# The down products of an MLP, moved as two halves of 256 columns instead of one of 512

**Trace summary.** One profiled execution on the slowest core, in us unless ns is written; L12 is line 12 of the kernel. 1 busy time (PEld: TensorE's weight loads), 2 busy tenths in 40 slices (PEclk: granted clock), 3 DMA queues, 4 the chain that ended last, 5 costly groups with the idle time before them and its releaser, 6 DMA issues.

```text
span 522.9 us, 9208 instructions
## 1 busy us (share of the span) xinstructions
PE 512.6 (98%) x3344; PEld 444.9 (85%) x3345; DVE 274.9 (53%) x741; ACT 218.4 (42%) x510; POOL 50.0 (10%) x105
## 2 busy tenths in 40 slices
PE   8999999989999999999999999999999999999997
PEld 4777888756999999998999999999989999899995
DVE  5788877857651555567666343333343333433332
ACT  4788777710441444467344233222242222422222
POOL 6000000002111111120200003000022000010000
PEclk9999999998999999999999999999999999999999
DMA  8399788730696499999420002100012000010001
GB/s 212 106 328 325 253 281 269 276 124 25 200 338 231 170 356 348 365 355 351 158 82 0 1 0 68 55 1 0 1 40 81 1 0 0 0 61 0 1 0 61
DMA packets 40685, 72.24 MB, mean 138 GB/s; under 512 B 4036, under 2 KB 10436, under 8 KB 40644
## 3 DMA queue, kind: packets, MB, share of 16 engines
q1 hardware_dynamic: 35746, 61.35, 34.0%
q0 software_dynamic: 2400, 7.87, 4.7%
q10 hardware_dynamic: 2498, 2.51, 1.4%
HBM read 57.56 MB, written 14.16 MB: 137 GB/s over the span
## 4 chain that ended last, share of the span: by engine, by line
PE 96%; DVE 2%; issue 1%; ACT 1%; DVEq 0%; POOL 0%; POOLq 0%
PE ps_out L1715 25%; PE ps_g L1378 25%; PE ps_h L1640 12%; PE ps_y L1378 10%; PE ps_qk L1399 4%; PE ps_turn L1429 4%; PE ps_pv L1463 4%; PE ps_pv L1444 2%; PE ps_pv L1477 1%; PE ps_pv L1442 1%; PE ps_x L1580 1%; PE ps_pv L1404 1%; PE ps_x L1678 1%; PE ps_turn L1434 1%; PE ps_h L1557 1%
## 5 line engine op out<-in xcount | busy, mean ns | idle before, releaser
L1378 PE MATMUL ps_g<-x_hi,w_hi 128*128 128x384 f32 x252 | 85.0, 337 | 0.0
L1352 DVE TENSOR_SCALAR g_raw<-g_raw 128x384 f32<-128x384 f32 x64 | 23.1, 361 | 117.3 <-ACT g_raw L947 113.3
L1378 PE MATMUL ps_g<-x_lo,w_hi 128*128 128x384 f32 x252 | 84.7, 336 | 0.0
L1378 PE MATMUL ps_g<-x_hi,w_lo 128*128 128x384 f32 x252 | 84.6, 336 | 0.0
L947 ACT ACTIVATE g_raw<-ps_g 128x384 f32<-128x384 f32 x64 | 31.5, 492 | 125.6 <-PE ps_g L1378 122.9
L1715 PE MATMUL ps_out<-w_hi,g_hi 128*128 128x512 f32 x192 | 75.4, 393 | 0.2
L1715 PE MATMUL ps_out<-w_hi,g_lo 128*128 128x512 f32 x192 | 75.4, 393 | 0.0
L1715 PE MATMUL ps_out<-w_lo,g_hi 128*128 128x512 f32 x192 | 75.4, 392 | 0.0
L1640 PEld LDWEIGHTS ps_h<-xg_t,up_w 128*128 128x128 f32 x576 | 65.6, 192 | 1.6 <-ACT xg_t L890 0.9
L1640 PE MATMUL ps_h<-xg_t,up_w 128*128 128x128 f32 x576 | 65.9, 275 | 0.7 <-ACT xg_t L890 0.7
L951 ACT ACTIVATE g_hi<-g_raw 128x384 fp32r<-128x384 f32 x64 | 33.7, 526 | 62.2 <-DVE g_raw L1355 62.2
(11 more groups left out here) (197 smaller groups left out, 733.9 us busy)
## 6 DMA issues: line engine op xcount, KB each, us to landing
raw<-in_moe_w SPq DMA_DIRECT2D x16, 1024.0 KB
up_w<-in_moe_w SPq DMA_DIRECT2D x16, 1024.0 KB, 10.1
raw<-in_moe_w_in SPq DMA_DIRECT2D x4, 1024.0 KB
raw<-in_moe_w_out SPq DMA_DIRECT2D x4, 1024.0 KB
rows<-zeros SPq DMA_DIRECT2D x2, 1792.0 KB, 11.2
v_pair<-in_v SPq DMA_DIRECT2D x8, 384.0 KB, 5.7
rows<-x_tok SPq DMA_DIRECT2D x6, 512.0 KB, 7.7
k_pair<-in_k SPq DMA_DIRECT2D x7, 432.0 KB, 4.4
```

The costliest lines, as they stand in the source:

```text
L1352: dve.tensor_scalar(g_raw[f % GB][:], g_raw[f % GB][:], 1.0, 1.0, ALU.min, ALU.subtract).then_inc(g_min_done, 1)
L1378: last = pe.matmul(to, w, x, start=start and m == 0, stop=stop and m == 2)
```

**Old kernel.**

| | us |
|---|---|
| three runs | 525.47, 523.68, 524.78 |
| median | 524.78 |
| span of the profiled execution (first to last instruction; no other time is given for it) | 522.9 |
| PE (matmul) busy | 512.6 (98%) |
| PEld (weight load, overlaps PE) busy | 444.9 (85%) |
| DVE (VectorE) busy | 274.9 (53%) |
| ACT (ScalarE) busy | 218.4 (42%) |

**Task.**

```python
def _moe2_ref(x, w_in, w_out):
    h = x @ w_in                                  # up:   1536 x 512  @ 512 x 2048
    g = np.where(h > 0.0, h, np.exp(np.minimum(h, 0.0)) - 1.0)
    return (g @ w_out).astype(np.float32)         # down: 1536 x 2048 @ 2048 x 512

def reference(**kwargs):
    ...
    x = _moe_ref(x=x, **moe_kwargs)
    return _moe2_ref(x=x, **moe2_kwargs)
```

**Modification.** In `down`, the helper `product` makes two matmuls with the same stationary tile, one for the first 256 columns and one for the last 256, into the two halves of the same bank. The first of them alone carries the `start` flag of the bank; the second of them is what the callers attach their semaphore to.

```diff
                 def product(i, act, weight, done=False):
-                    return pe.matmul(ps_out[i][:], act[f % GB][:, i * P:(i + 1) * P], weight,
-                                     start=(f == 0 and act is g_hi and weight is high), stop=(f == FT - 1 and done))
+                    for cols in (slice(0, D // 2), slice(D // 2, D)):
+                        last = pe.matmul(ps_out[i][:, cols], act[f % GB][:, i * P:(i + 1) * P], weight[:, cols],
+                                         start=(f == 0 and act is g_hi and weight is high and cols.start == 0),
+                                         stop=(f == FT - 1 and done), skip_group_check=True)
+                    return last
```

**Predicted.** TensorE's own stream was taken as the bound where the change acts; 576 added matmuls at a fixed 13 to 19 ns each, loads otherwise hidden, add 7.5 to 11 us to 524.8 us: 534 us, range 529 to 547.

**Outcome.** Change in run time: +0.8%.

The changed kernel takes 528.94 us (median of 5 runs, 527.7 to 529.73) against 524.78 us (5 runs, 523.68 to 525.61): a ratio of 1.008, 95% interval 1.0066 to 1.0094. It is slower by 4.2 us, less than half of the 9.2 us that were forecast. The profiled execution took 529.73 us, with a span of 527.9 us.

A forecast was written before the change was run, and what follows sets the result against it.

The forecast's parts named there:

- by way of the stream of matmuls: Down products in the MLP: TensorE's own stream is the bound, so any added product cost goes straight into the end.
- the fixed price of a matmul: Down products: each added matmul costs a fixed 13 to 19 ns beyond its columns, 7.5 to 11 us over 576.
- The 226 ns: Distance between starts of undivided 512-column down products, from 423.98 less 422.17 over 8; two halves were put at 242 ns.
- The question whether the load still hides: Behind 256 columns, about 107 ns, a load that can follow another within 109 ns was called just enough.
- an upward range: Down halves: if load and columns don't quite fit and a half takes 135 ns, the time is 550 us.
- The strongest way to the other side: Second halves: fixed cost belongs to a weight change, so they add nothing; time stays 524.8 us (within 0.3%: 0.08).

**Why the prediction was only half right.**

**That it would be slower, and by way of the stream of matmuls: right.** TensorE was said to be the bound of the MLP with nothing idle before its products. The span from the first to the last down product grew from 266.2 to 270.5 us, idle time before the products is 0.1 us in all, and the median grew by 4.2 us, from 524.78 to 528.94 us.

**The main cause: a weight load of 128 columns hides behind 512 moved columns, and not quite behind 256.** Each half has a load of its own, and pays about 3 ns for it. It was shown by kernels with 64 stationary columns instead of 128, that is with a shorter load. Divided, that took the span of the down products from 270.5 to 267.1 us, and a half from 118.9 to 116.1 ns. Undivided, it gained nothing: 267.0 us where it had been 266.2 us with the full load. So the split costs 4.3 us with the full load, and with the short one 0.1 us against the undivided kernel with the same short load, or 0.9 us against the kernel before. (The whole kernels with short loads took 524.81 us divided and 524.65 us undivided.)

How long a load takes is an estimate. The recorded loads, 189 ns for 128 columns and 134 ns for 64, make 0.86 ns per column, so 128 columns are about 110 ns of work. The Trainium skill ("TensorE: Matmul & The Clock Gate", section "LDWEIGHTS (loading the stationary operand)") gives P / 1.2 ns for P stationary columns, by which 128 are an estimated 107 ns. The slope of this case, 110 ns, is near to that. Products of 128 moved columns with loads of 128, elsewhere in the kernel before, follow each other every 112 ns:

```profile
141.13 7.14 PE ps_h L1640 x64
```

So a load takes about as long as 256 columns, which stream in 114 to 117 ns, depending on the step, when the load is short. By these figures it should still just fit; it costs 1.4 to 4.8 ns a half all the same, and why so close a fit is not a free one is not shown.

**The step that failed: the fixed price of a matmul, taken as 13 to 19 ns for each one added.** The prediction took 174.5 ns for 384 columns and 226 ns for 512, charged the columns at about one per cycle of 2.4 GHz, called what was left a fixed price that a second matmul pays again, and put the load at nothing in its sum. The split cost 7.1 ns for each product, and hardly any of that is a price of the matmul as such. The MLP's steps come in two kinds, in groups of four. With short loads two matmuls of 256 columns take 228.2 ns in one kind and 233.8 ns in the other, where one matmul of 512 with its load hidden takes 226.9 and 233.0 ns. By this comparison a second matmul as such adds about 1 ns. The columns are dearer than was assumed: 230.7 / 512 and 174.7 / 384 with full loads, and 116.1 / 256 with short ones, all make 0.45 ns per column, where one column per cycle of 2.4 GHz would make 0.417. The granted clock was 1.00 of full speed in these stretches, so the clock is not the reason. The Trainium skill ("TensorE: Matmul & The Clock Gate", section "Back-to-back issue gap") has N / 2.4 + 2.5 ns as the isolated gap of a matmul of N moved columns at 2.4 GHz, about 216 ns for 512. In the stream of this case it is 227 to 233 ns, and the measurement decides.

**A second fault in the same term: one step was taken for all.** The 226 ns came from one step of 9 products. Half of the steps ran at 227 ns and half at 233 ns (2.04 and 2.10 us for 9), with a mean of 230.7 ns. With that mean, a line through 384 and 512 columns rises by 56.0 ns for 128 columns and leaves 6.7 ns; it puts a half at 118.7 ns (118.9 measured) and the cost at 6.7 ns for each product, 3.9 us in all, or 528.6 us. So such a line would have hit the time, with a remainder that it calls the matmul's and that goes, for the most part, when the load is made shorter. That the kernel became slower, as forecast, was therefore in part luck: the price had the right sign under the wrong name.

**The question whether the load still hides: the right question, answered "just enough".** It was answered by 109 ns for products of 128 columns with their loads, from a share of 12% of the chain; unrounded that is 112 ns. Beside 107 ns for 256 columns neither figure is "enough", but the sum charged the load nothing, and the guard was an upward range, with a half at 135 ns and 550 us. The load falls short by about 3 ns for each half and not by 14. The range therefore leaned the wrong way: its lower end, 529 us, lay just above the measured 528.94 us.

**The strongest way to the other side, that a second half with the same weights adds nothing: wrong.** Second halves start 118.2 ns after the first, first halves 119.2 ns after a second. Each matmul has its own recorded load, 1,152 of them, whether or not the stationary tile is the same.

**Not settled.** With 64 stationary columns not only the load is halved but also the rows of the result. That a narrower product of 512 columns streams faster is ruled out by the undivided kernel with short loads (232.3 ns against 230.7), but at 256 columns the load and the narrower result were not taken apart by themselves. A kernel with short loads in the second halves alone (525.95 us) lay in between and did not show in which spacing the load is paid.

**What to carry to other kernels.**

Before dividing the moved columns of a product, set the time in which a piece streams beside the time in which its stationary tile loads. At 512 moved columns of fp32r a load of 128 was hidden (a shorter load gained nothing); at 256 the two are about equal (an estimated 110 ns against 114 to 117 ns), and each piece paid about 3 ns. So leave a margin: near equality the load is not free. And take a spacing as a mean over many steps: one step gave a price about twice too large, and the mean would have given the right one. What a remainder is a price of, a line through two widths doesn't tell; for that, change the load and the columns one at a time.

**What the runs showed that was not expected.**

- Where the load is hidden or short, the spacing of fp32r products is in proportion to the columns moved: a mean of 0.45 ns each at 256 (64 stationary columns), 384 and 512, at a granted clock of 1.00. That is 8 to 9% over one column per cycle of 2.4 GHz. With 128 stationary columns, 256 columns take 118.9 ns, 0.46 ns each.
- Undivided products of the same shape ran at 227 ns in four steps and at 233 ns in the next four, in turn, over the whole MLP. Each group of four reads one weight slot, and always the same in a block, so slot and place in the block can't be told apart here. Shifting the slots by 32 bytes, to a common remainder modulo 64, changed nothing (524.14 and 524.12 us); with 64 stationary columns the two kinds nearly vanished undivided (2.08 to 2.09 us) and stayed divided (2.06 and 2.10 us). The reason stays open.
